# First exponents of four heads at once, tables of later decays moved behind the second tile, and the first step's x taken part by part

## The diff under test

The rows of the two gates are given in four copies, at partitions 0, 32, 64 and 96, where there were two, at 0 and 64. Each pair of the first exponents' products, of heads `2q` and `2q + 1`, is issued for both tiles in a row, each of the four on its own copy and into its own bank, and ScalarE waits for all pairs ahead of the first exponential. TensorE so has no exponents left to do between the scores of tile 0 and tile 1. The tables of the later decays come behind `within(0)` and `within(1)` on TensorE and behind both tiles' `finish` on VectorE; the subtraction of 16 x 640 numbers that the second table needs goes from VectorE to GpSimd. The clearing of `att_sb` goes the other way. `turn(0)` comes ahead of the small product with `last_row_sb`, and the odd part of tile 1's turned x goes to another bank. The first gate product waits for the high parts of x, the low parts and the odd parts apart from each other, and VectorE does the low parts of both tiles ahead of the odd ones.

```diff
@@ -76,7 +76,8 @@
 NG = B * H
-FIRST_ROWS = HP + NG
+QUARTER = P // 4
+FIRST_ROWS = 3 * QUARTER + NG
 EXPO = 3
 RAW = 3
@@ -201,6 +202,10 @@
         def att_out(n):
             return yt[:, n % 2, :], xn[:, n % 2, :]
+        def odd_ps(n):
+            return value_ps[0:ODD, 0:P] if n == 1 else turned_ps(n)[0:ODD, 2 * P:3 * P]
         y_banks = turns + [c_ps] + out_ps
@@ -253,6 +258,8 @@
         xn_done = sem("xn_done")
         t_done = sem("t_done")
         first_xhi = sem("first_xhi")
+        xhi_part = sem("xhi_part")
+        xlo_part = sem("xlo_part")
         xhi_done = sem("xhi_done")
         x_done = sem("x_done")
         in_done = sem("in_done")
@@ -399,8 +406,6 @@
         @block.gpsimd
         def _(pool):
-            for i in range(2):
-                nc.gpsimd.memset(att_sb[:, i, Q0:V0], 0.0).then_inc(cleared, 1)
             steps = [0]
             def then(ins):
@@ -472,6 +477,9 @@
                                             ALU.subtract).then_inc(w_lo, 1)
             weigh_keys(0)
+            rest = slice(P, S)
+            pool.wait_ge(a_done, 3)
+            nc.gpsimd.tensor_tensor(ig[0:NG, rest], ig[0:NG, rest], stab[0:NG, rest], ALU.subtract).then_inc(a_done, 1)
             weigh_keys(1)
             lo_weights(0)
             inverse_rms(0)
@@ -521,7 +529,7 @@
                 if n < FIRST:
                     act.wait_ge(tab_done, 1)
-                    act.wait_ge(args_done, n + 1)
+                    act.wait_ge(args_done, PAIRS)
                 else:
                     act.wait_ge(tab_done, 3)
                     act.wait_ge(arg_done, n - FIRST + 1)
@@ -567,9 +575,11 @@
                     act.wait_ge(consts_in, 16)
                 tok = slice(n * P, (n + 1) * P)
                 for k in range(2):
-                    nc.scalar.activation(x_hi[:, k, tok], turned_ps(n)[:, k * P:(k + 1) * P], ACT.Copy,
-                                         scale=rms_sb[:, k:k + 1])
-                nc.scalar.activation(x_odd[0:ODD, tok], turned_ps(n)[0:ODD, 2 * P:3 * P], ACT.Copy,
+                    ins = nc.scalar.activation(x_hi[:, k, tok], turned_ps(n)[:, k * P:(k + 1) * P], ACT.Copy,
+                                               scale=rms_sb[:, k:k + 1])
+                if n < FIRST:
+                    ins.then_inc(xhi_part, 1)
+                nc.scalar.activation(x_odd[0:ODD, tok], odd_ps(n), ACT.Copy,
                                      scale=rms_sb[0:ODD, 2:3]).then_inc(xhi_done, 1)
             def hi_weights(i):
@@ -714,6 +724,8 @@
             dve.sem_inc(hid_done, RING)
+            for i in range(2):
+                nc.vector.memset(att_sb[:, i, Q0:V0], 0.0).then_inc(cleared, 1)
             then(nc.vector.memset(restart, 1.0))
             then(nc.vector.memset(restart.rearrange("p (n t) -> p n t", t=P)[:, :, 0:1], 0.0))
@@ -743,9 +755,6 @@
             def later_tables():
                 dve.wait_ge(tab_ps, 2)
                 nc.vector.tensor_copy(a_tab[:, NG:], later_a_ps).then_inc(tab_done, 1)
-                nc.vector.tensor_tensor(ig[0:NG, rest], ig[0:NG, rest], m, ALU.subtract).then_inc(a_done, 1)
-            def later_biases():
                 dve.wait_ge(tab_ps, 3)
                 dve.wait_ge(tab_done, 2)
                 nc.vector.tensor_tensor(c_tab[:, NG:], later_c_ps, a_tab[:, NG:], ALU.subtract).then_inc(tab_done, 1)
@@ -822,26 +831,40 @@
                 dve.wait_ge(consts_in, 16)
                 dve.wait_ge(t_done, 1)
                 for k in range(2):
-                    nc.vector.tensor_scalar(x_hi[:, k, 0:P], turned_ps(0)[:, k * P:(k + 1) * P], rms_sb[:, k:k + 1],
-                                            None, ALU.mult)
-                nc.vector.tensor_scalar(x_odd[0:ODD, 0:P], turned_ps(0)[0:ODD, 2 * P:3 * P], rms_sb[0:ODD, 2:3],
+                    ins = nc.vector.tensor_scalar(x_hi[:, k, 0:P], turned_ps(0)[:, k * P:(k + 1) * P],
+                                                  rms_sb[:, k:k + 1], None, ALU.mult)
+                ins.then_inc(xhi_part, 1)
+                nc.vector.tensor_scalar(x_odd[0:ODD, 0:P], odd_ps(0), rms_sb[0:ODD, 2:3],
                                         None, ALU.mult).then_inc(first_xhi, 1)
-            def x_low(n):
-                if n:
+            def x_low_main(n):
+                if n == 1:
+                    dve.wait_ge(xhi_part, FIRST)
+                elif n:
                     dve.wait_ge(xhi_done, n)
                 else:
                     dve.wait_ge(first_xhi, 1)
                 tok = slice(n * P, (n + 1) * P)
                 for k in range(2):
-                    nc.vector.scalar_tensor_tensor(
+                    ins = nc.vector.scalar_tensor_tensor(
                         out=x_lo[:, k, tok], in0=turned_ps(n)[:, k * P:(k + 1) * P],
                         scalar=rms_sb[:, k:k + 1], in1=x_hi[:, k, tok].bitcast(F32),
                         op0=ALU.mult, op1=ALU.subtract)
+                if n < FIRST:
+                    ins.then_inc(xlo_part, 1)
+            def x_low_odd(n):
+                if n:
+                    dve.wait_ge(xhi_done, n)
+                tok = slice(n * P, (n + 1) * P)
                 nc.vector.scalar_tensor_tensor(
-                    out=x_odd[ODD:P, tok], in0=turned_ps(n)[0:ODD, 2 * P:3 * P],
+                    out=x_odd[ODD:P, tok], in0=odd_ps(n),
                     scalar=rms_sb[0:ODD, 2:3], in1=x_odd[0:ODD, tok].bitcast(F32),
                     op0=ALU.mult, op1=ALU.subtract).then_inc(x_done, 1)
+            def x_low(n):
+                x_low_main(n)
+                x_low_odd(n)
             def gated(s, n):
@@ -906,14 +929,15 @@
             for n in range(FIRST):
                 for z in range(2):
                     scores(n, z)
-            later_tables()
             for n in range(FIRST):
                 denominator(n)
                 finish(n)
-            later_biases()
+            later_tables()
             first_x_high()
-            x_low(0)
-            x_low(1)
+            for n in range(FIRST):
+                x_low_main(n)
+            for n in range(FIRST):
+                x_low_odd(n)
             first_state(0)
             first_state(1)
@@ -991,14 +1015,15 @@
                         nc.tensor.matmul(args_ps(n, z)[:, :].rearrange("p (q t) -> p q t", q=PAIRS), unit[:, :],
                                          unseen[:, :].unsqueeze(1).broadcast_to([P, PAIRS, P]), start=True, stop=False)
-            def first_exponents(n):
-                for q in range(PAIRS):
+            def first_exponents(q):
+                for n in range(FIRST):
                     for z in range(2):
                         r = n * H + 2 * q + z
-                        rows = slice(z * HP, z * HP + NG)
+                        r0 = (2 * n + z) * QUARTER
+                        rows = slice(r0, r0 + NG)
                         last = nc.tensor.matmul(args_ps(n, z)[:, q * P:(q + 1) * P],
-                                                ident_sb[rows, z * HP + r:z * HP + r + 1].broadcast_to([NG, P]),
+                                                ident_sb[rows, r0 + r:r0 + r + 1].broadcast_to([NG, P]),
                                                 acum[rows, 0:P], start=False, stop=q == PAIRS - 1)
                 last.then_inc(args_done, 1)
@@ -1062,10 +1087,13 @@
             def turn(n):
                 pe.wait_ge(xn_done, n + 1)
+                if n == 0:
+                    pe.wait_ge(tab_done, 2)
                 _, x = att_out(n)
                 for k in range(2):
                     nc.tensor.transpose(turned_ps(n)[:, k * P:(k + 1) * P], x[:, k * P:(k + 1) * P], ident_sb)
-                nc.tensor.transpose(turned_ps(n)[0:ODD, 2 * P:3 * P], x[:, 2 * P:DM], ident_sb).then_inc(t_done, 1)
+                nc.tensor.transpose(odd_ps(n), x[:, 2 * P:DM], ident_sb).then_inc(t_done, 1)
             def in_product(ps, w, c0, lo, cols, n, tiles=0):
@@ -1077,7 +1105,12 @@
                       (part(0, 0), x_lo[:, 0, cols]), (part(1, 0), x_lo[:, 1, cols]),
                       (part(2, 0), x_odd[:, cols]), (part(2, 1), x_odd[:, cols])]
                 for j, (lhs, rhs) in enumerate(xs):
-                    if tiles and j == 4:
+                    if tiles and j == 0:
+                        pe.wait_ge(xhi_part, tiles)
+                    elif tiles and j == 4:
+                        pe.wait_ge(xlo_part, tiles)
+                    elif tiles and j == 6:
                         pe.wait_ge(x_done, tiles)
                     last = nc.tensor.matmul(ps[:, 0:n], lhs, rhs, start=(j == 0), stop=(j == len(xs) - 1))
                 return last
@@ -1162,31 +1195,28 @@
             unseen_tokens()
             pe.wait_ge(consts_in, 16)
             pe.wait_ge(a_done, 1)
-            first_exponents(0)
-            pe.wait_ge(a_done, 2)
-            table(first_c_ps, ig, 0, 1)
+            for q in range(PAIRS):
+                if q == PAIRS // 2:
+                    pe.wait_ge(a_done, 2)
```

(15 more changed lines are left out.)

## What the kernel has to compute

```python
def _attn_ref(q, k, v, i_gate, f_gate, o_gate):
    for t in range(S):
        m_new = np.maximum(f_gate[:, :, t] + m, i_gate[:, :, t])
        f_stab = np.exp(f_gate[:, :, t] + m - m_new)
        i_stab = np.exp(i_gate[:, :, t] - m_new)
        m = m_new
        C = f_stab * C + i_stab * np.einsum('bhd,bhe->bhde', vt, kt)
        n = f_stab * n + i_stab * kt
        h_tilde = np.einsum('bhde,bhe->bhd', C, qt)
        denom = np.maximum(np.abs((n * qt).sum(-1)), 1.0)
        y[:, :, t] = sigmoid(o_gate[:, :, t]) * h_tilde / denom

def _moe_ref(x, w_gate, w_val, w_out, rms_g):       # 320 -> 1536 -> 320
    xn = x / np.sqrt(np.mean(x * x, axis=-1, keepdims=True) + 1e-06) * rms_g
    g = xn @ w_gate
    return g * sigmoid(g) * (xn @ w_val) @ w_out

def _moe2_ref(x, w_in, w_out):                      # 320 -> 2048 -> 320
    h = x @ w_in
    return np.maximum(0.01 * h, h) @ w_out
```

## Where the time went without the edit

| | before |
|---|---|
| median of 3 runs | 446.25 us (446.0 to 446.79) |
| profiled execution, its own time | 446.04 us |
| profiled execution, span | 444.3 us |
| TensorE (PE) busy | 433.1 us, 97% |
| VectorE (DVE) busy | 234.1 us, 53% |
| ScalarE (ACT) busy | 195.3 us, 44% |
| GpSimd (POOL) busy | 93.6 us, 21% |
| granted TensorE clock | 1.0 of full speed throughout |

### One profiled run, no edit

One profiled execution on the slowest core, in us unless ns is written; L12 is line 12 of the kernel. 1 busy time (PEld: TensorE's weight loads), 2 busy tenths in 40 slices (PEclk: granted clock), 3 DMA queues, 4 the chain that ended last, 5 costly groups with the idle time before them and its releaser, 6 DMA issues.

```text
span 444.3 us, 8226 instructions
## 1 busy us (share of the span) xinstructions
PE 433.1 (97%) x3237; PEld 378.3 (85%) x3237; DVE 234.1 (53%) x434; ACT 195.3 (44%) x431; POOL 93.6 (21%) x99
## 2 busy tenths in 40 slices
PE   6989999999999999999999999999999999999997
PEld 5888889999788888887888888998999999999996
DVE  7577777666557645555533335354333333533544
ACT  3677674555354525234333226544343343333332
POOL 3587953221112111001333103440000000000000
PEclk9999999999999999999999999999999999999999
DMA  6687642323303130000322101300000000010101
GB/s 205 240 280 238 193 167 72 100 94 106 121 1 124 46 130 0 1 1 0 97 66 65 32 2 32 104 28 1 0 1 0 1 1 1 22 39 0 61 0 59
DMA packets 10628, 30.38 MB, mean 68 GB/s; under 512 B 1296, under 2 KB 3200, under 8 KB 10592
## 3 DMA queue, kind: packets, MB, share of 16 engines
q1 hardware_dynamic: 10592, 29.88, 21.0%
HBM read 27.87 MB, written 2.01 MB: 67 GB/s over the span
## 4 chain that ended last, share of the span: by engine, by line
PE 83%; POOL 5%; issue 5%; ACT 3%; DVE 2%; DMA 1%; SPq 1%; POOLq 0%; DVEq 0%; ACTq 0%
PE gate_ps L1082 23%; PE value_ps L1082 23%; PE out_ps L1119 9%; PE out_ps L1155 9%; PE turn_ps L1155 6%; POOL w_sb L463 3%; PE out_ps L1123 3%; PE c_ps L1155 3%; PE turn_ps L1018 2%; PE turn_ps L1057 2%; PE turn_ps L1035 1%; DMA att_sb<-in_qk 1%; POOL w_sb L465 1%; ACT w_sb L586 1%; PE c_ps L1047 1%
## 5 line engine op out<-in xcount | busy, mean ns | idle before, releaser
L1082 PE MATMUL gate_ps<-x_hi,w_sb 128*128 128x512 f32 (+1 forms) x280 | 68.7, 367 | 2.8 <-DVE act_buf L850 1.5
L1082 PE MATMUL value_ps<-x_hi,w_sb 128*128 128x512 f32 (+1 forms) x280 | 68.7, 367 | 0.0
L1082 PEld LDWEIGHTS gate_ps<-x_hi,w_sb 128*128 128x128 f32 x280 | 47.2, 190 | 11.6 <-issue 1.5
L1082 PEld LDWEIGHTS value_ps<-x_hi,w_sb 128*128 128x128 f32 x280 | 47.5, 190 | 7.3 <-DVE hid L856 0.6
L875 DVE TENSOR_TENSOR h_lo<-hid,h_hi 128x512 fp32r<-128x512 f32 x48 | 33.2, 693 | 33.7 <-ACT h_hi L611 33.7
L606 ACT ACTIVATE h_hi<-hid 128x512 fp32r<-128x512 f32 (+1 forms) x46 | 24.6, 535 | 59.1 <-DVE hid L856 59.0
L850 DVE SCALAR_TENSOR_TENSOR act_buf<-act_buf,gate_ps 128x512 f32<-128x512 f32 (+1 forms) x46 | 26.0, 566 | 43.9 <-ACT act_buf L592 43.8
L1119 PE MATMUL out_ps<-h_hi,w_sb 128*128 128x512 f32 (+1 forms) x184 | 48.2, 348 | 0.0
L870 DVE TENSOR_TENSOR h_lo<-hid,h_hi 128x512 fp32r<-128x512 f32 (+1 forms) x46 | 36.3, 790 | 21.4 <-ACT h_hi L606 21.1
L611 ACT ACTIVATE h_hi<-hid 128x512 fp32r<-128x512 f32 x48 | 30.4, 632 | 37.7 <-DVE hid L863 36.6
L592 ACT ACTIVATE act_buf<-gate_ps 128x512 f32<-128x512 f32 (+1 forms) x46 | 23.0, 500 | 48.9 <-PE gate_ps L1082 48.8
(11 more groups left out here) (147 smaller groups left out, 797.0 us busy)
## 6 DMA issues: line engine op xcount, KB each, us to landing
raw<-in_w SPq DMA_DIRECT2D x12, 544.0 KB, 4.8
att_sb<-in_tok SPq DMA_DIRECT2D x12, 484.0 KB, 5.1
raw<-in_w SPq DMA_DIRECT2D x16, 352.0 KB, 3.0
expo<-decay_scratch SPq DMA_DIRECT2D x10, 512.0 KB, 5.4
att_sb<-in_qk SPq DMA_DIRECT2D x24, 160.0 KB
out_y<-y_acc SPq DMA_DIRECT2D x12, 160.0 KB, 1.9
consts_sb<-in_consts SPq DMA_DIRECT2D x1, 129.5 KB, 2.3
y_acc<-in_first_gates SPq DMA_DIRECT2D x1, 80.0 KB, 2.4
```

Source lines behind the costliest of these rows:

```text
L1082: last = nc.tensor.matmul(ps[:, 0:n], lhs, rhs, start=(j == 0), stop=(j == len(xs) - 1))
```

## A guess before measuring

TensorE was taken as all but full behind 60 us, the change acting on a chain through all engines before 23 us; minus 1.5 us at the first gate product, 1.3 us in sum, gave 444.9 us, range 443.9 to 446.2 us.

## Timing with the edit

Change in run time: -0.43%.

| | before | after |
|---|---|---|
| median of 7 runs each | 446.48 us (446.0 to 446.79) | 444.48 us (444.2 to 445.15) |
| ratio, 95% interval | | 0.9957, 0.9947 to 0.9967 |
| profiled execution, own time / span | 446.04 / 444.3 us | 444.44 / 442.7 us |
| TensorE (PE) busy | 433.1 us | 430.6 us |

The kernel became 2.0 us faster by the medians, 1.5 to 2.4 us by the interval. The traces can so account for 1.6 us.

What follows compares the result with a forecast made beforehand.

Steps and rivals of the forecast that it cites:

- The path through the set-up: Before the first gate product: tile 1's 2.08 us of exponent passes and ScalarE's 1.54 us wait go, minus 1.5 us.
- Four row groups side by side: First exponents on TensorE: all four row groups share the passes of tile 0, so the second tile's 2.08 us go.
- The rival: Row groups don't run side by side, first exponents end 2 us later; with crowded queues and shared VectorE time, about 447.2 us.
- The tables: On VectorE before the first turn: later tables and their 0.80 us subtraction no longer stand ahead of the denominators.
- x part by part: At the first gate product's start: waiting for x part by part gives some 0.3 us of the 1.5 us gain.
- Not all of it lives: Behind the first gate product: VectorE's gate and weight work pace; third weight's rounding moves 1.2 us, total 1.3 us less.

## Review

### Why the prediction was right

The main cause of the 2.0 us is the packing of the first exponents: four small products of 16 rows side by side on TensorE's four row groups, all of them ahead of the scores. Put alone into the old kernel, it gave 444.82 us against 446.59 us, a ratio of 0.9963 (0.9949 to 0.9977), where the whole change gave 0.9957 (0.9947 to 0.9967). The whole change without it gave 0.9988 (0.9978 to 0.9997).

**The path through the set-up: right.** The forecast was that the 16 passes (2.08 us) for tile 1's exponents vanish from between the two tiles' scores and that ScalarE runs on without its 1.54 us wait, for 1.5 us. ScalarE began tile 1's exponentials at 10.07 instead of 11.53 us, 1.46 us earlier. With the exponents put back it waited 1.47 us again and the first turn (the transposing of tile 0's result into columns of x) was back at 20.22 us, against 18.61 us with the whole change and 20.32 us before. The forecast for that turn was 18.7 us.

**Four row groups side by side: right.** The rival was that they don't run together. Eight rounds of four passes took from 5.3 to about 7.6 us; in the first five the four starts lay within 0.05 us, in the last three one group ran 0.17 us behind the others. With the order kept and tile 1's passes put on tile 0's two row groups, they lasted to 9.35 us, and the first turn was at 20.33 us: the gain was gone. In the Trainium skill, "TensorE: Matmul & The Clock Gate", section "Measured speedup vs the span model", four packed row tiles of 32 rows and 512 columns gave 3.07 times the speed. That is against single passes; this case was packed by two already, and going from two to four nearly halved the stretch, 4.0 to 2.3 us, so the trace agrees with tiles running together.

**The tables: right in sign, near nothing in size.** The forecast counted it as part of the gain up to the first turn that the tables of the later decays leave VectorE's way. With the tables alone put back, that turn came 0.22 us later and the first gate product at 21.31 us, just as with the whole change; the time was 444.88 us against 446.59 us for the old kernel. With the tables moved away VectorE began tile 0's denominators 0.99 us earlier, then waited 0.69 us for TensorE's product of tile 1 with v, and began tile 1's 0.21 us earlier; the rest went into the small product that now stands between the two turns.

**x part by part: right, and of no use to the end.** Taking x in parts was forecast to bring some 0.3 us at the first gate product's start. From the second turn to that start it was 1.66 us with the whole change, and 1.91 us in the three kernels that take x whole: the old one, the one with the exponents alone, and the changed one with x taken whole. So it brought 0.25 us there. The parts also end the product earlier: ScalarE's first tanh, which follows its end, came at 23.39 instead of 23.95 us in the kernel with the exponents alone. It didn't last: GpSimd's fading of the state, ahead of its split of the first layer's last weight near 65 us, came at 64.55 and 64.59 us in the two kernels.

**"Not all of it lives": right in kind, too low in size.** The forecast said that TensorE's third gate product waits for VectorE, that the loads, roundings and splits of the weights pace one another there, and it drew the shift at the end from the rounding of the third weight. That is how it went. In all eight traces the third gate product started 5.81 to 5.83 us behind GpSimd's split of the third weight, with the split anywhere from 22.53 to 24.87 us: VectorE's subtraction ahead of its gate ended only 0.27 to 0.29 us behind the split of the fourth weight, which follows that of the third. What TensorE alone won got lost: the kernel with the exponents put back ended its first gate product 0.5 us earlier than the old kernel (tanh at 25.00 against 25.52 us), and its third gate product and the fading near 65 us came 0.11 us later.

The term that was mis-sized is the shift of that rounding: 1.2 us were forecast, and it moved by 1.50 us (23.39 to 21.89 us), the split with it (24.65 to 23.15 us), the third gate product too (30.47 to 28.97 us). It hangs on ScalarE's work on the second tile's x and so on the second turn, which was said to gain 1.2 us behind the small product and gained 1.45 (21.10 to 19.65 us). So the fading came 1.57 us earlier (66.12 to 64.55 us) and the span was 1.6 us shorter, where the forecast had 1.3 us. With the rounding of the third weight moved ahead of two small exponentials, split and third gate product came 0.62 us earlier still and the fading 0.67; the profiled execution took 0.62 us less than the changed kernel's, but the kernel's time, a ratio of 0.9958 (0.9944 to 0.9972), can't be told apart from the changed kernel's 0.9957.

**The time.** 444.48 us lay inside 443.9 to 446.2 us and 0.4 us below the likeliest 444.9. The traces account for 1.6 of the 2.0 us; the profiled execution of the old kernel was itself 0.4 us below its median.

Open: the change without the packing was still 0.6 us faster than the old kernel (0.1 to 1.0 us by its interval), and the change with all exponents first but on two row groups 0.4 us (0.0 to 0.9), but their traces put them at or behind the old kernel near 65 us. Part of this is the choice of executions: the profiled one of the old kernel was 0.4 us below its median, and that with two row groups took 446.45 us, 0.6 us above its median of 445.81. Which part of the rest of the change brings the 0.6 us is not shown.

### What to carry to other kernels

Where small products of few rows (16 here) stand between two things another engine waits for, copy their operands to all four row groups (partitions 0, 32, 64 and 96) before anything else is reordered: here that nearly halved 4 us of passes and freed a 1.5 us wait. Find the row that hands a shift on (here the split of the third weight) and count gains there; a first gate product that ended 0.5 us earlier beside that row left nothing at 65 us. Such a row shows itself in several traces: the distance from it to a later one stays (5.81 to 5.83 us in eight traces) while other distances change. Compare two traces by such distances and not by times from the start. Work taken off an engine ahead of a join pays only up to the next arrival at that join: VectorE's first denominators came 0.99 us earlier, and the second ones 0.21 us.

### What the runs showed of the hardware

The pace of TensorE's passes in the first step differed between profiles whose granted clock reads 1.00 throughout, that of the old kernel among them. Passes of 256 columns followed one another every 0.21 us (256 columns at 1.2 GHz are 0.213 us) until about 24.7 us in the changed kernel and about 26 us in the old one, and every 0.12 us from then on, near 2.4 GHz; in the kernel with the rounding of the third weight moved ahead they were fast from 21.3 us. Rows of the changed kernel on both sides of the turn:

```profile
23.15 1.05 PE L1115 MATMUL value_ps<-x_hi,w_sb 128*128 128x256 f32 x4
...
24.80 0.63 PE L1115 MATMUL gate_ps<-x_hi,w_sb 128*128 128x256 f32 x4
```

The Trainium skill, "TensorE: Matmul & The Clock Gate", section "Seeing it yourself", warns that the trace's clock events have been unreliable on trn2. This case agrees: in the stretch from 21 to 25 us the column read 1.00 in the changed kernel and 0.50 in the changed kernel with x taken whole, and both went at 0.21 us a pass. For a few passes the spacing of their rows is the better clock. This also moves single rows of two profiles by some tenths of a microsecond without any change in the kernel.

VectorE's subtraction of 128x256 numbers beside GpSimd's split of 128x1024 ended 0.27 to 0.29 us behind the split in eight of eight traces, however long before that VectorE's row starts; it was noted with 1.59 to 2.22 us there and with 0.43 us beside an idle GpSimd. Such a long row is so best read as a wait for the other engine.
